# Three fused layers on one core: order of the last ten pairs on ScalarE, VectorE, GpSimd and TensorE

## The chip, the core and the metric

The kernel runs on one core of a Trainium2 chip. The metric is the device time of one execution, in microseconds (us). The kernel before took 1294.95 us (median of 3 runs, 1291.88 to 1295.78). One further execution was recorded by the hardware profiler: 1292.81 us in all, of which the profile's span covers 1291.0 us.

## The reference

The input is x, 2 sequences of 4096 rows of 192 numbers, so 8192 rows. Three layers follow each other:

```
attention-like:  w = softmax(weight) over 7 taps, per head;  x = causal 7-tap filter of x, 24 channels a head
first MLP:       h = x @ w_in (192 -> 2048);  g = max(0.01*h, h);  x = g @ w_out (2048 -> 192)
second MLP:      h = x @ w_in
                 P = a0 + a1*h + a2*h^2 + a3*h^3
                 Q = 1 + |b0|*|h| + |b1|*h^2
                 out = (P / (Q + 1e-6)) @ w_out
```

## The kernel before, in words

The 8192 rows are cut into 16 blocks of 512, and the 2048 hidden features of a block into 8 "pairs" of 2 x 128 features, so each MLP has 128 pairs. A hidden tile is 128 partitions x 1024 numbers: two features' tiles of 512 rows. TensorE works on numbers split in a high and a low part, so one up projection is 10 matmuls of 128x512 (`up`), and one down projection is 6 matmuls with the high part of the activation and 4 with the low part (`down`).

The first MLP runs LEAD = 10 pairs ahead of the second. `every_step` emits `step(n)` for n from -10 to 117, in which both MLPs have work, and then `tail(n)` for the last ten pairs of the second MLP, when the first has none left (TAIL = 118, PAIRS = 128). Here these ten are called p0 to p9 (p0 is pair 118). Each engine has a program of its own, written in this order by hand; engines meet only at semaphores, and each engine executes its instructions in order. Nothing is scheduled by a planner.

One pair of the second MLP passes through these operations (line of the kernel before, engine):

- up projection into PSUM, TensorE (L750)
- |h| into `rec` (`absolute`, L404), |b1|*|h| + |b0| into `den` (`slope`, L412), a3*h + a2 into `pol` (`first_power`, L419), all ScalarE
- `den * |h|`, GpSimd (`denominator`, L349)
- 1/sqrt(den + 1.000001), then its square, ScalarE (`reciprocal`, L425 and L428)
- two products that finish the cubic, VectorE (`polynomial`, L605, L607); in the last ten pairs they write back into the PSUM tile of h
- the quotient's high part (`quotient_hi`, L587), its product with the denominator (`product`, L593), and the residue (`residue`, L599), all VectorE
- the quotient's low part, residue times reciprocal, GpSimd (`quotient_lo`, L354); for p9 on VectorE (L660)
- down projection, TensorE (L760 to L762 with the high part, L769 and L770 with the low part)

In the last ten pairs three PSUM tiles take turns as the hidden tile (h2, h1, acc0), and three SBUF tiles as the denominator (den0, pol1, den1). Three tiles `rec` take turns all the time. So `absolute` and `slope` of pair n wait for the low quotient of pair n-3, which is the last to read their tiles, and TensorE's up projection of n waits for the residue of n-3. TAIL_MOVE and TAIL_OUT say at which of the ten steps the finished result of block 14 is copied from its accumulator (L480), and turned by 8 small matmuls (L716, L717) and copied for its way out (L438). TAIL_END is the step behind p9's at which block 15 leaves.

Of the kernel before, what the change touches and what calls it, by code (L numbers as in the profile page):

```python
# [31 lines left out]
LEAD = 10  # L32
LAG1 = 1
LAG2 = 2
LAG2_TAIL = 3
TAIL_MOVE, TAIL_OUT, TAIL_END = 5, 8, 3

CONV_AT, XT_AT, SPLIT_AT, FOLD_AT, OUT_AT = 7, 6, 7, 1, 2
CONV_1 = -4
# [6 lines left out]
def conv_mlp_mlp(nc: bass.Bass, x, weight, w_in1, w_out1, w_in2, w_out2, a, b, out):  # L46
    B, S, D = x.shape
# [10 lines left out]
    BLOCKS = B * S // COLS  # L58
    PER_SEQ = S // COLS
    PAIRS = BLOCKS * STEPS  # L60
    TAIL = PAIRS - LEAD
# [8 lines left out]
    with ExitStack() as ctx:  # L70
# [3 lines left out]
        def psum(name, shape):  # L74
            return ctx.enter_context(nc.psum_tensor(name, shape, F32))
# [40 lines left out]
        h1 = psum("h1", [P, 2, COLS])  # L116
        h2 = psum("h2", [P, 2, COLS])
        acc = [psum(f"acc{m}", [P, 2, COLS]) for m in range(2)]
# [17 lines left out]

        def out_ps(c):

            ps = acc[0] if c == BLOCKS - 2 else h1
            return ps[:, :, 0:2 * D]  # L140

        def moved_dve(c):

# [58 lines left out]
        def wait(eng, s, value):  # L202

            if value > 0:
                eng.wait_ge(s, value)
# [5 lines left out]
        def every_step(step, tail):  # L211

            for n in range(-LEAD, TAIL):
                step(n)
            for n in range(TAIL, PAIRS + TAIL_END + 1):
                tail(n)
# [35 lines left out]
        def den_of(n):  # L252

            return (den[0], pol[1], den[1])[(n - TAIL) % 3] if n >= TAIL else den[n % 2]

        def pol_of(n):

            return pol[0] if n >= TAIL else pol[n % 2]

        def pol_3_all(n):  # L260

            return hidden_2_all(n) if n >= TAIL else pol[n % 2][:, :]
# [63 lines left out]
        @block.gpsimd  # L326
        def _(pool):
            nc.gpsimd.memset(zero_halo[:, :], 0.0).then_inc(s_zero, 1)
            nc.gpsimd.memset(eye[:, :], 0.0).then_inc(s_eye, 1)
            nc.gpsimd.memset(modulo, 0.0).then_inc(s_modulo, 1)  # L330
            nc.gpsimd.memset(inside, 1.0).then_inc(s_inside, 1)
            pool.wait_ge(s_eye, 1)
            nc.gpsimd.affine_select(out=eye[:, :], in_=eye[:, :], compare_op=ALU.not_equal, fill=1.0, base=0,
                                    pattern=[[1, P]], channel_multiplier=-1).then_inc(s_eye, 1)
            pool.wait_ge(s_modulo, 1)
            nc.gpsimd.affine_select(out=modulo, in_=modulo, compare_op=ALU.not_equal, fill=1.0, base=0,
                                    pattern=[[0, CYC], [1, K]], channel_multiplier=-1).then_inc(s_modulo, 1)
            pool.wait_ge(s_inside, 1)
            nc.gpsimd.affine_select(out=inside, in_=inside, compare_op=ALU.is_ge, fill=0.0, base=1 - CT,
                                    pattern=[[1, CT]], channel_multiplier=1).then_inc(s_inside, 1)  # L340
            pool.wait_ge(s_inside, 2)
            nc.gpsimd.affine_select(out=inside, in_=inside, compare_op=ALU.is_ge, fill=0.0, base=CROWS - 1,
                                    pattern=[[-1, CT]], channel_multiplier=-1).then_inc(s_inside, 1)

            def denominator(n):
                pool.wait_ge(s_slope, n + 1)
                if n < TAIL:
                    wait(pool, s_res, n)
                nc.gpsimd.tensor_tensor(den_of(n)[:, :], den_of(n)[:, :], rec[n % RECS][:, :], ALU.mult).then_inc(s_den, 1)  # L349

            def quotient_lo(n):
                pool.wait_ge(s_res, n + 1)
                wait(pool, s_acc2, n - 1)
                nc.gpsimd.tensor_tensor(lo2[n % 2][:, :], den_of(n)[:, :], rec[n % RECS][:, :], ALU.mult).then_inc(s_lo2, 1)  # L354

            def step(n):
                if n >= 0:
                    denominator(n)
                if n >= 1:
                    quotient_lo(n - 1)  # L360

            def tail(n):
                if n == TAIL:
                    quotient_lo(TAIL - 1)
                if n < PAIRS:
                    denominator(n)
                if TAIL <= n - 2 < PAIRS - 1:
                    quotient_lo(n - 2)

            every_step(step, tail)  # L370

        @block.scalar
        def _(act):
# [24 lines left out]
            def absolute(n):  # L398
                if n == 0:
                    act.wait_ge(s_coef, 2)  # L400
                    act.wait_ge(s_wlo, 2 * PIECES)
                act.wait_ge(s_h2, n + 1)
                wait(act, s_lo2, n + 1 - RECS)
                nc.scalar.activation(rec[n % RECS][:, :], hidden_2_all(n), ACT.Abs).then_inc(s_abs, 1)  # L404
# [17 lines left out]
            def reciprocal(n):  # L422
                r = rec[n % RECS][:, :]
                act.wait_ge(s_den, n + 1)
                nc.scalar.activation(r, den_of(n)[:, :], ACT.Abs_reciprocal_sqrt,  # L425
                                     bias=one[:, 0:1]).then_inc(s_rsq, 1)
                act.wait_ge(s_rsq, n + 1)
                nc.scalar.activation(r, r, ACT.Square).then_inc(s_rec, 1)  # L428
# [6 lines left out]
            def out_copies(c):  # L435
                act.wait_ge(s_ot, c + 1)
                wait(act, s_stored, 16 * c)
                nc.scalar.activation(out_tok[:, :, :], out_ps(c), ACT.Copy).then_inc(s_ot_copy, 1)  # L438
# [36 lines left out]
            def tail(n):  # L475
                c = BLOCKS - 1
                if n == TAIL + TAIL_MOVE:
                    act.wait_ge(s_acc2, STEPS * c)
                    act.wait_ge(s_ot, c - 1)
                    nc.scalar.activation(out_cm[:, :, :], acc[1][:, :, :], ACT.Copy).then_inc(s_out_a, 1)  # L480
                if n == TAIL + TAIL_OUT:
                    out_copies(c - 1)
                if n < PAIRS:
                    absolute(n)
                    slope(n)
                    first_power(n)
                if n == TAIL:
                    split_x2(c)
                if TAIL <= n - 1 < PAIRS:
                    reciprocal(n - 1)  # L490
                if n == PAIRS + TAIL_END:
                    out_leaves(c)
                    act.wait_ge(s_ot, c + 1)
                    act.wait_ge(s_stored, 16 * c)
                    nc.scalar.activation(out_tok[:, 0, :], out_ps(c)[:, 0, :], ACT.Copy).then_inc(s_ot_copy, 1)
# [20 lines left out]
        def _(dve):  # L516
# [79 lines left out]
            def residue(n):  # L596
                k = n % 2
                dve.wait_ge(s_back, n + 1)
                V.scalar_tensor_tensor(den_of(n)[:, :], pol_3_all(n), coef_a[:, 0:1], den_of(n)[:, :],  # L599
                                       ALU.add, ALU.subtract).then_inc(s_res, 1)  # L600

            def polynomial(n):
                k = n % 2
                dve.wait_ge(s_lin, n + 1)
                V.tensor_tensor(pol_of(n)[:, :], pol_of(n)[:, :], hidden_2_all(n), ALU.mult).then_inc(s_pol2, 1)  # L605
                dve.wait_ge(s_pol2, n + 1)
                V.scalar_tensor_tensor(pol_3_all(n), pol_of(n)[:, :], coef_a[:, 1:2], hidden_2_all(n),  # L607
                                       ALU.add, ALU.mult).then_inc(s_pol, 1)
# [38 lines left out]
            def tail(n):  # L647
                c = BLOCKS - 1
                if n == TAIL + 1:
                    split_x2(c)  # L650
                if n < PAIRS:
                    polynomial(n)
                if TAIL <= n - 1 < PAIRS:
                    quotient_hi(n - 1)
                    product(n - 1)
                    residue(n - 1)
                if n == PAIRS:
                    dve.wait_ge(s_res, PAIRS)
                    dve.wait_ge(s_acc2, PAIRS - 2)
                    V.tensor_tensor(lo2[(PAIRS - 1) % 2][:, :], den_of(PAIRS - 1)[:, :], rec[(PAIRS - 1) % RECS][:, :],  # L660
                                    ALU.mult).then_inc(s_lo2_last, 1)
                if n == PAIRS + TAIL_END:
                    out_moves(c)
                    dve.wait_ge(s_ot, c + 1)
                    dve.wait_ge(s_stored, 16 * c)
                    V.tensor_copy(out_tok[:, 1, :], out_ps(c)[:, 1, :]).then_inc(s_ot_rest, 1)
# [14 lines left out]
        def _(pe):  # L681
# [205 lines left out]
            def tail(n):  # L887
# [19 lines left out]
                if n == TAIL + 1:  # L907
                    down_tail(TAIL - 2)
                    down_tail(TAIL - 1)
                if TAIL <= n - LAG2_TAIL < PAIRS:  # L910
                    down_tail(n - LAG2_TAIL)
                if n == PAIRS + TAIL_END:
# [45 lines left out]
```

## Time and profile before

| what | value |
|---|---|
| time, median of 3 runs | 1294.95 us |
| profiled execution / its span | 1292.81 / 1291.0 us |
| PE (TensorE) busy | 1253.8 us, 97% |
| DVE (VectorE) busy | 1040.7 us, 81% |
| ACT (ScalarE) busy | 1042.2 us, 81% |
| POOL (GpSimd) busy | 611.0 us, 47% |
| granted TensorE clock, mean | 0.986 |
| last stretch, from the first up projection without work of the first MLP | about 1203 us to the end |

The shares are a mean over the whole program. Over most of it TensorE is busy all the time; only in the last 85 us do its gaps open. How the engines stand to each other there is in the rows below.

### The profile page before, as it was taken

Reading aid. Unit: us, or ns where it says so; the run is one execution under the profiler, and the core shown is the slowest. Engines: PE = TensorE matmul, PEld = TensorE weight load, DVE = VectorE, ACT = ScalarE, POOL = GpSimd, SP = SyncE. Lnnn points to the kernel's source line nnn. Section 1 sums busy time; section 2 is a strip of 40 time slices with the busy share of each in tenths; the row PEclk is TensorE's granted clock in tenths of the full one; section 3 lists DMA queues with packets and bytes.
Section 4 is the critical chain, followed back from the end, with each engine's and each line's share of the span. In section 5 each row is a group of like instructions: output and inputs, shape, how many; then the busy total and the mean of one; then the engine's idle time right before and its main releaser. Section 6 shows DMA issues by size and latency. Waiting matters only on the chain.

```text
span 1291.0 us, 14902 instructions
## 1 busy us (share of the span) xinstructions
PE 1253.8 (97%) x5772; PEld 1032.4 (80%) x5772; DVE 1040.7 (81%) x903; ACT 1042.2 (81%) x1025; POOL 611.0 (47%) x267
## 2 busy tenths in 40 slices
PE   7989999999999999999999999999999999999876
PEld 5878888888888888888888888888888888878654
DVE  4568888888788878878788888888878887887886
ACT  5677888888888888888888888888888888888774
POOL 0034454454544554544545445445454455454663
PEclk8999999999999999999999999999999999999987
DMA  7200000000000000000000000000000000000000
GB/s 195 73 14 1 1 27 1 26 1 1 26 1 26 1 26 1 1 26 1 26 1 27 1 1 26 1 26 1 1 26 1 26 1 13 1 1 14 0 13 13
DMA packets 24180, 21.35 MB, mean 17 GB/s; under 512 B 1998, under 2 KB 23086, under 8 KB 24110
## 3 DMA queue, kind: packets, MB, share of 16 engines
q1 hardware_dynamic: 23806, 19.35, 5.1%
q10 hardware_dynamic: 304, 1.05, 0.3%
q8 instruction: 46, 0.75, 0.2%
q14 instruction: 24, 0.20, 0.1%
HBM read 14.09 MB, written 6.29 MB: 16 GB/s over the span
## 4 chain that ended last, share of the span: by engine, by line
PE 90%; POOL 3%; DVE 3%; issue 2%; ACT 1%; DMA 0%; SPq 0%; POOLq 0%; ACTq 0%; DVEq 0%
PE h L750 43%; PE acc L760 9%; PE acc L769 8%; PE acc L770 8%; PE acc L762 8%; PE acc L761 8%; PE h L690 2%; POOL lo L354 1%; POOL den L349 1%; PE h L717 1%; PE h L716 1%; POOL pol L349 1%; PE h L704 0%; PE h L705 0%; DVE den L593 0%
## 5 line engine op out<-in xcount | busy, mean ns | idle before, releaser
L750 PE MATMUL h<-xs,wa 128*128 128x512 f32 x2530 | 610.1, 392 | 11.3 <-DVE den L599 4.7
L349 POOL TENSOR_TENSOR den<-den,rec 128x1024 f32<-128x1024 f32 x125 | 300.9, 2407 | 655.6 <-DVE den L599 410.8
L750 PEld LDWEIGHTS h<-xs,wa 128*128 128x128 f32 x2530 | 476.1, 189 | 118.9 <-DVE pol L607 8.7
L354 POOL TENSOR_TENSOR lo<-den,rec 128x1024 fp32r<-128x1024 f32 x124 | 299.4, 2414 | 6.7 <-DVE den L599 6.7
L587 DVE SCALAR_TENSOR_TENSOR hi<-pol,coef_a,rec 128x1024 fp32r<-128x1024 f32 x118 | 151.6, 1284 | 113.0 <-issue 70.2
L769 PE MATMUL acc<-lo,wb 128*128 128x512 f32 x512 | 200.7, 392 | 8.4 <-POOL lo L354 7.4
L760 PE MATMUL acc<-hi,wb 128*128 128x512 f32 x512 | 204.7, 400 | 3.0 <-DVE xs L580 1.7
L404 ACT ACTIVATE rec<-h 128x1024 f32<-128x1024 f32 x125 | 128.4, 1027 | 93.2 <-PE h L750 86.4
L761 PE MATMUL acc<-hi,wb 128*128 128x512 f32 x512 | 200.5, 392 | 0.0
L762 PE MATMUL acc<-hi,wb 128*128 128x512 f32 x512 | 200.4, 391 | 0.0
L770 PE MATMUL acc<-lo,wb 128*128 128x512 f32 x512 | 200.0, 391 | 0.0
L605 DVE TENSOR_TENSOR pol<-pol,h 128x1024 f32<-128x1024 f32 x125 | 152.5, 1220 | 54.1 <-ACT pol L419 51.6
L613 DVE TENSOR_TENSOR lo<-h,hi 128x1024 fp32r<-128x1024 f32 x128 | 156.2, 1220 | 39.1 <-ACT hi L465 39.1
L461 ACT ACTIVATE h<-h 128x1024 f32<-128x1024 f32 x128 | 129.4, 1011 | 58.0 <-PE h L750 58.0
L425 ACT ACTIVATE rec<-den,one 128x1024 f32<-128x1024 f32 x125 | 143.7, 1150 | 38.5 <-POOL den L349 38.5
L412 ACT ACTIVATE den<-rec,coef_b 128x1024 f32<-128x1024 f32 x125 | 155.9, 1247 | 3.1
L593 DVE SCALAR_TENSOR_TENSOR den<-den,hi 128x1024 f32<-128x1024 f32 x125 | 154.2, 1233 | 4.3
L599 DVE SCALAR_TENSOR_TENSOR den<-pol,coef_a,den 128x1024 f32<-128x1024 f32 x118 | 151.6, 1285 | 4.1
L607 DVE SCALAR_TENSOR_TENSOR pol<-pol,coef_a,h 128x1024 f32<-128x1024 f32 x118 | 151.2, 1281 | 4.2
L419 ACT ACTIVATE pol<-h,coef_a 128x1024 f32<-128x1024 f32 x125 | 149.5, 1196 | 0.4
L428 ACT ACTIVATE rec<-rec 128x1024 f32<-128x1024 f32 x128 | 135.9, 1062 | 4.1
L465 ACT ACTIVATE hi<-h 128x1024 fp32r<-128x1024 f32 x128 | 131.6, 1028 | 8.5 <-PE acc L770 4.6
(113 smaller groups left out, 957.8 us busy)
## 6 DMA issues: line engine op xcount, KB each, us to landing
out<-out_tok SPq DMA_DIRECT2D x16, 384.0 KB, 2.8
x_tok<-in_x SPq DMA_DIRECT2D x64, 82.5 KB
rec<-in_moe_w_out SPq DMA_DIRECT2D x4, 384.0 KB, 4.1
x_tok<-in_x SPq DMA_DIRECT2D x16, 78.0 KB
pol<-in_moe_w_out SPq DMA_DIRECT2D x3, 384.0 KB, 4.0
den<-in_moe_w_in SPq DMA_DIRECT2D x2, 512.0 KB, 5.5
rec<-in_moe_w_in SPq DMA_DIRECT2D x4, 256.0 KB, 5.2
pol<-in_moe_w_in ACTq DMA_DIRECT2D x1, 512.0 KB, 5.1
```

What stands on the lines that cost most here:

```text
L349: nc.gpsimd.tensor_tensor(den_of(n)[:, :], den_of(n)[:, :], rec[n % RECS][:, :], ALU.mult).then_inc(s_den, 1)
L354: nc.gpsimd.tensor_tensor(lo2[n % 2][:, :], den_of(n)[:, :], rec[n % RECS][:, :], ALU.mult).then_inc(s_lo2, 1)
L412: nc.scalar.activation(den_of(n)[:, :], rec[n % RECS][:, :], ACT.Identity, scale=coef_b[:, 1:2], bias=coef_b[:, 0:1]).then_inc(s_slope, 1)
L593: V.scalar_tensor_tensor(den_of(n)[:, :], den_of(n)[:, :], 1.000001, hi2[k][:, :].bitcast(F32), ALU.add, ALU.mult).then_inc(s_back, 1)
L605: V.tensor_tensor(pol_of(n)[:, :], pol_of(n)[:, :], hidden_2_all(n), ALU.mult).then_inc(s_pol2, 1)
L613: V.tensor_tensor(lo1[k][:, :], hidden_1_all(m - LEAD), hi1[k][:, :].bitcast(F32), ALU.subtract).then_inc(s_lo1, 1)
L750: last = T.matmul(dst[:, half, :], lhs, xs[m][:, part, :], start=(j == 0), stop=(j == 4))
L760: T.matmul(acc[m][:, 0, :], w_hi, hi[:, cols], start=first and half == 0, stop=False)
L761: T.matmul(acc[m][:, 0, :], w_lo, hi[:, cols], start=False, stop=False)
L762: T.matmul(acc[m][:, 1, :], w_mix, hi[:, cols], start=first and half == 0, stop=False)
L769: T.matmul(acc[m][:, 0, :], w_hi, lo[:, cols], start=False, stop=stop)
L770: last = T.matmul(acc[m][:, 1, :], w_mix, lo[:, cols], start=False, stop=stop)
```

## The change

Only the last ten pairs are touched. The number and shape of all instructions stay; their order changes:

- ScalarE: `reciprocal(n-1)` stands ahead of `absolute(n)`, `slope(n)`, `first_power(n)`, and not behind them.
- VectorE: `quotient_hi`, `product`, `residue` of n-1 stand ahead of `polynomial(n)`.
- GpSimd: behind `denominator(n)` comes `quotient_lo(n-1)`, and not that of n-2. At the first of the ten steps this puts `denominator(118)` ahead of `quotient_lo(117)`.
- TensorE: behind the up projection of n comes the down projection of n-2 (LAG2_TAIL 2), and not that of n-3.
- The copies of blocks 14 and 15 come one step earlier (TAIL_MOVE 4, TAIL_OUT 7, TAIL_END 2). With TAIL_OUT 7 the hidden tile that is free there is h1, so `out_ps` loses its special case with acc0.

```
-LAG2_TAIL = 3
-TAIL_MOVE, TAIL_OUT, TAIL_END = 5, 8, 3
+LAG2_TAIL = 2
+TAIL_MOVE, TAIL_OUT, TAIL_END = 4, 7, 2
...
         def out_ps(c):
-            ps = acc[0] if c == BLOCKS - 2 else h1
-            return ps[:, :, 0:2 * D]
+            return h1[:, :, 0:2 * D]
...
 (GpSimd)    def tail(n):
-                if n == TAIL:
-                    quotient_lo(TAIL - 1)
                 if n < PAIRS:
                     denominator(n)
-                if TAIL <= n - 2 < PAIRS - 1:
-                    quotient_lo(n - 2)
+                if n - 1 < PAIRS - 1:
+                    quotient_lo(n - 1)
...
 (ScalarE)       if n == TAIL + TAIL_OUT:
                     out_copies(c - 1)
+                if TAIL <= n - 1 < PAIRS:
+                    reciprocal(n - 1)
                 if n < PAIRS:
                     absolute(n)
                     slope(n)
                     first_power(n)
                 if n == TAIL:
                     split_x2(c)
-                if TAIL <= n - 1 < PAIRS:
-                    reciprocal(n - 1)
...
 (VectorE)
-                if n < PAIRS:
-                    polynomial(n)
                 if TAIL <= n - 1 < PAIRS:
                     quotient_hi(n - 1)
                     product(n - 1)
                     residue(n - 1)
+                if n < PAIRS:
+                    polynomial(n)
```

ScalarE from p6 (hidden tile h2, reciprocal rec1, denominator den0) to p7 (h1, rec2, pol1), in the kernel before:

```order
L404 ACTIVATE rec1<-h2 128x1024
L412 ACTIVATE den0<-rec1,coef_b 128x1024
L419 ACTIVATE pol0<-h2,coef_a 128x1024
L425 ACTIVATE rec0<-den1,one 128x1024
L428 ACTIVATE rec0<-rec0 128x1024
L404 ACTIVATE rec2<-h1 128x1024
L412 ACTIVATE pol1<-rec2,coef_b 128x1024
```

The same place now, where the lines are three lower (L401 is `absolute`, L409 `slope`, L416 `first_power`, L422 and L425 `reciprocal`, L435 the copy of block 14):

```order
L401 ACTIVATE rec1<-h2 128x1024
L409 ACTIVATE den0<-rec1,coef_b 128x1024
L416 ACTIVATE pol0<-h2,coef_a 128x1024
L435 ACTIVATE out_tok<-h1 128x768
L422 ACTIVATE rec1<-den0,one 128x1024
L425 ACTIVATE rec1<-rec1 128x1024
```

Behind the first three instructions of p6 stood the reciprocal of p5 (rec0); now it is the reciprocal of p6 itself (rec1), with the copy of block 14 ahead of it.

GpSimd at its last rows, before (L349 `denominator`, L354 `quotient_lo`):

```order
L349 TENSOR_TENSOR den1<-den1,rec0 128x1024
L354 TENSOR_TENSOR lo2_0<-den0,rec1 128x1024
L349 TENSOR_TENSOR den0<-den0,rec1 128x1024
L354 TENSOR_TENSOR lo2_1<-pol1,rec2 128x1024
L354 TENSOR_TENSOR lo2_0<-den1,rec0 128x1024
```

And now (L348 `denominator`, L353 `quotient_lo`):

```order
L348 TENSOR_TENSOR den1<-den1,rec0 128x1024
L353 TENSOR_TENSOR lo2_1<-pol1,rec2 128x1024
L348 TENSOR_TENSOR den0<-den0,rec1 128x1024
L353 TENSOR_TENSOR lo2_0<-den1,rec0 128x1024
```

Between the denominators of p8 (den1) and p9 (den0) stood the low quotient of p6 (den0, rec1 of p6); now it is that of p7 (pol1, rec2). The low quotients of p7 and p8 stood both behind the last denominator; now only that of p8 does.

## Rows read from the trace of the kernel before

**Rows 1.** Stretches: us, busy (x instructions) by engine, granted clock, DMA share, GB/s.

```profile
1100.00:1198.00 98.00, 96.66 (x438) 79.58 (x437) 81.51 (x70) 81.05 (x79) 50.87 (x22) 1.00 0.02 5
...
1257.00:1265.00 8.00, 8.00 (x28) 6.37 (x27) 3.29 (x4) 5.10 (x5) 2.79 (x2) 0.73 0.03 11
```

**Rows 2.** Waits from 1205 us to the end: us in total, times, longest.

```profile
ACT rec L404 <- POOL lo L354: 7.6, 5, 1.7
```

**Rows 3.** GpSimd in order of time: start us, us, line, operation [idle before <-releaser].

```profile
1194.89 2.41 POOL L349 TENSOR_TENSOR den<-den,rec 128x1024 f32<-128x1024 f32 x1 [4.01 <-DVE den L599]
...
1214.45 2.46 POOL L349 TENSOR_TENSOR den<-den,rec 128x1024 f32<-128x1024 f32 x1 [3.40 <-ACT den L412]
...
1229.62 2.40 POOL L349 TENSOR_TENSOR pol<-pol,rec 128x1024 f32<-128x1024 f32 x1 [2.47 <-ACT pol L412]
1231.97 2.37 POOL L354 TENSOR_TENSOR lo<-den,rec 128x1024 fp32r<-128x1024 f32 x1
1236.82 2.40 POOL L349 TENSOR_TENSOR den<-den,rec 128x1024 f32<-128x1024 f32 x1 [2.47 <-ACT den L412]
...
1276.88 2.36 POOL L354 TENSOR_TENSOR lo<-den,rec 128x1024 fp32r<-128x1024 f32 x1 [2.76 <-DVE den L599]
```

**Rows 4.** ScalarE in order of time, from the last whole step on.

```profile
1197.33 1.16 ACT L425 ACTIVATE rec<-den,one 128x1024 f32<-128x1024 f32 x1 [0.28 <-POOL den L349]
1198.52 1.06 ACT L428 ACTIVATE rec<-rec 128x1024 f32<-128x1024 f32 x1
...
1205.34 1.03 ACT L433 ACTIVATE xs<-acc 128x1024 fp32r<-128x1024 f32 x1 [1.19 <-PE h L750]
...
1231.70 1.06 ACT L428 ACTIVATE rec<-rec 128x1024 f32<-128x1024 f32 x1
1232.67 1.01 ACT L480 ACTIVATE out_cm<-acc 128x1024 f32<-128x1024 f32 x1
1234.43 1.03 ACT L404 ACTIVATE rec<-acc 128x1024 f32<-128x1024 f32 x1 [0.76 <-POOL lo L354]
1235.49 1.24 ACT L412 ACTIVATE den<-rec,coef_b 128x1024 f32<-128x1024 f32 x1
1236.64 1.19 ACT L419 ACTIVATE pol<-acc,coef_a 128x1024 f32<-128x1024 f32 x1
...
1242.73 1.24 ACT L412 ACTIVATE den<-rec,coef_b 128x1024 f32<-128x1024 f32 x1
...
1254.32 0.79 ACT L438 ACTIVATE out_tok<-acc 128x768 f32<-128x768 f32 x1
...
1268.13 1.25 ACT L412 ACTIVATE den<-rec,coef_b 128x1024 f32<-128x1024 f32 x1
```

**Rows 5.** VectorE in order of time, from the last whole step on.

```profile
1199.66 1.29 DVE L587 SCALAR_TENSOR_TENSOR hi<-pol,coef_a,rec 128x1024 fp32r<-128x1024 f32 x1 [0.88 <-issue]
...
1200.98 1.23 DVE L593 SCALAR_TENSOR_TENSOR den<-den,hi 128x1024 f32<-128x1024 f32 x1
1202.25 1.28 DVE L599 SCALAR_TENSOR_TENSOR den<-pol,coef_a,den 128x1024 f32<-128x1024 f32 x1
...
1208.19 0.69 DVE L580 TENSOR_TENSOR xs<-acc,fold 64x512 fp32r<-64x512 f32 x1
...
1213.45 1.22 DVE L593 SCALAR_TENSOR_TENSOR den<-den,hi 128x1024 f32<-128x1024 f32 x1
...
1278.03 2.30 DVE L593 SCALAR_TENSOR_TENSOR den<-den,hi 128x1024 f32<-128x1024 f32 x1
...
1281.68 1.23 DVE L660 TENSOR_TENSOR lo<-den,rec 128x1024 fp32r<-128x1024 f32 x1
```

**Rows 6.** TensorE's up projections of p5, p7 and p8, in order of time.

```profile
1229.80 2.57 PE L750 MATMUL acc<-xs,wa 128*128 128x512 f32 x10 [1.41 <-DVE den L599]
...
1244.23 4.14 PE L750 MATMUL h<-xs,wa 128*128 128x512 f32 x10 [1.40 <-DVE pol L599]
...
1255.16 4.64 PE L750 MATMUL acc<-xs,wa 128*128 128x512 f32 x10 [2.34 <-ACT out_tok L438]
```

## The prediction

> **What bounds the kernel now.** I read the stretches first. While the first MLP still has work, TensorE is busy 96.66 of 98 us, and nothing there is touched [rows 1]. The change can act only in the last 85 us. For them I asked next who waits for whom: ScalarE's |h| waits five times for GpSimd's low quotient [rows 2]. That names a loop, and the timelines give its links, start to start. From slope to the denominator 1.33 us (1235.49 to 1236.82) [rows 3, 4]; from denominator to low quotient behind it 2.35 (1229.62 to 1231.97) [rows 3]; from low quotient of p2 to |h| of p5, which takes over its tile, 2.46 (1231.97 to 1234.43) [rows 3, 4]; from |h| to slope 1.06 [rows 4]. The sum is 7.20 us a pair, and slope to slope is 1242.73 - 1235.49 = 7.24 [rows 4]. So the last ten pairs are bound by this loop between ScalarE and GpSimd. A pair's 20 matmuls are not the bound: ten of them take 2.57 us at full clock [rows 6], 5.1 for twenty.
>
> **The old loop opens.** Where |h| of n now waits for the low quotient of n-3, this one was issued behind the denominator of n-2, not n-1, and so ended a pair earlier. That wait goes. What is late next is the reciprocal, since it now stands ahead of |h| of the next pair: slope(n), denominator(n), square root(n), square(n), |h|(n+1), slope(n+1). Links: 1.33; denominator to square root 2.44 (1194.89 to 1197.33) [rows 3, 4]; root to square 1.19, square to the next instruction 0.97, |h| to slope 1.06 [rows 4]. Sum 6.99. The new loop is only 0.2 us shorter than the old.
>
> **A port in the new loop.** The product (den times high quotient) is the one VectorE instruction in the ten pairs, with p9's low quotient, that reads two SBUF tiles; the others read a PSUM tile. Twice it overlaps GpSimd in this trace. At 1278.03 it took 2.30 us where others take 1.22, and GpSimd's operation ended at 1279.24: an overlap of 1.21 cost 1.08 [rows 3, 5]. At 1213.45 the product was first and ended at 1214.67; the denominator started at 1214.45 and took 2.46, against 2.40: an overlap of 0.22 cost 0.06 [rows 3, 5]. So the second one waits for the first, less about 0.15. In the old order a product began just as the low quotient ended. In the new one, counted from the start of square(n-1), the product starts at 1.14 + 1.32 [rows 4, 5] and ends at 3.68, and the denominator of n starts at 0.97 + 1.06 + 1.33 = 3.36: an overlap of 0.32, which costs 0.32 - 0.16 = 0.16 in every pair. I take 7.15 us for a pair; without this cost it is 6.99, with the whole overlap 7.31.
>
> The Trainium skill (SBUF — State Buffer, section Who interferes with whom) says that a VectorE instruction with two SBUF inputs and a GpSimd instruction that reads SBUF exclude each other, and that the later one blocks for the whole of the first. The row of 2.30 us agrees with that; the row of 2.46 shows less than its overlap. By that rule of the Trainium skill the period would be the 7.31 above; this is a rival below.
>
> **The start.** The split of the second MLP's input starts at 1205.34 as before, since it waits for the up projection of p1 [rows 4]. Then come root 1206.28 (0.94 on), square 1207.47, |h| of p1 1208.44, slope of p1 1209.50. VectorE is free from the last split at 1208.19 + 0.72 = 1208.91 [rows 5]; the high quotient of p0 starts there, its product is 1210.23 to 1211.45, and the denominator of p1 starts at 1210.83. Overlap 0.62, cost 0.46. So slope of p2 is at 1209.50 + 6.99 + 0.46 = 1216.95, and slope of p9 at 1216.95 + 7 x 7.15 = 1267.00. Before, it was at 1268.13 [rows 4]: 1.1 us gained over all the ten pairs.
>
> **The end.** From slope of p9: 1.33 to the denominator, 0.16 port, 2.44 to the root, 1.19, 1.14 to the high quotient, 1.32 to the product, 1.27 to the residue, 1.31 to p9's low quotient (1.28 plus a hand-over), 1.23 for it [rows 3 to 5]. That is 11.39: it ends at 1278.39. Before, it ended at 1281.68 + 1.23 = 1282.91 [rows 5]. The reciprocal of p9 no longer stands behind that of p8, and the low quotient of p8 is off GpSimd before the product of p9, so its 1.08 goes. Together -4.5 us. The four matmuls, copies and the transfer behind it are as before.
>
> **What eats some of it.** First, block 14's copies. The copy of the accumulator (1.01 us) now stands between first_power and square root of p3, in time in which ScalarE waits for GpSimd: from slope, first_power ends at 1.15 + 1.19 = 2.34, the denominator at 1.33 + 2.41 + 0.16 = 3.9. So it costs nothing, and so does the 0.79 of the other copy itself [rows 4]. But TensorE's up projection of p7 waits for the latter. Slope of p6 is at 1216.95 + 4 x 7.15 = 1245.55, first_power ends at 1247.9, the copy at 1248.7. The transposes are earlier: the low quotient of p4 ends about 1244.6, and 4 + 8 matmuls of at most 0.26 fit before 1247.9. Up projection of p7: at full clock 2.57 it ends at 1251.3, ahead of |h| of p7 at 1251.64. At low clock it takes 4.64 [rows 6] and ends at 1253.4: 1.7 late. At this very place the row of before shows 4.64 after a pause of 2.34 us, and 4.14 after one of 1.40; one after 1.41 kept 2.57 [rows 6]. (Clock levels 2.4 and 1.2 GHz; the granted mean was 0.73 in that stretch [rows 1].) TensorE will stand about 2 us before the low matmuls of p4 (7.15 less 20 x 0.26) and 1 us or more before p7. I take the low clock: +1.7. Second, ahead of the very last four matmuls there is now a pause of over 2 us: 4 x (0.46 - 0.26) = 0.8 if the clock falls, nothing if not; I take 0.4.
>
> In the other pairs a low clock is hidden: between the end of the low quotient of n-2 and |h| of n+1 lie 7.0 us, and 4 + 10 matmuls at low clock are 14 x 0.46 = 6.5.
>
> Hidden or without price: GpSimd has two operations, 4.8 us, in 7.15. VectorE has high quotient 1.32, product 1.27, residue 1.3, and the two of the cubic, estimated from these at 2.5, so 6.4 in 7.15; the cubic now ends about 0.7 us before the next high quotient, cover enough, but the thinnest. The denominator of p0 ahead of p-1's low quotient: that low quotient ends near 1208, its matmuls come at 1208.7. SP's output transfer of block 14 is earlier and off the path.
>
> **Sum.** -1.1 at slope of p9, -3.4 behind it, +1.7, +0.4: -2.4 us. Against the profiled execution (1292.81) this is 1290.4; the median of the runs is 2.1 us above that execution, and I carry the difference over: 1294.95 - 2.4 = 1292.5.
>
> **Rivals.**
> 1. The clock holds at p7 and at the end. For: one up projection kept 2.57 after 1.41 us of waiting. Against: the two rows that did not. -4.5 to -4.1, so 1290.6. Chance 0.20.
> 2. The port costs nothing in this order, because the product is first and nearly through. For: only 0.06 in the one such row. Against: the overlap is half as long again. 0.46 + 8 x 0.16 = 1.7 more; -4.1 with the clock's cost, -6.2 without, so 1289.5. Chance 0.12.
> 3. The denominator waits for the whole rest of the product. For: the 1.08 us of the product that came second. Against: the 0.06. 9 x 0.16 = 1.4 less, -1.0, so 1294.0. Chance 0.18. This is what the Trainium skill's rule above would give.
> 4. Slower: TensorE stays at low clock. A pair's 20 matmuls then take 20 x 0.46 = 9.3 us, 2.1 over the loop, and TensorE becomes the bound. For: it pauses 2 us once in every pair now, in one piece, where before there were two shorter pauses. Against: at low clock the pause vanishes within a pair, so that TensorE is busy without a break, as in the stretch whose granted clock is 1.00 [rows 1]. It decides from two pairs wholly at low clock on; at six of the eight it is 6 x 2.1 - 4.5 = +8, so 1303. Chance 0.08.
>
> My forecast as summed has the remaining 0.42. That the order does not change as said is excluded by the rows of the order shown with the change.
>
> 0.3% is 3.9 us, about what a measurement of this kernel tells from no change. Faster by more: rival 2 mostly, half of rival 1, some spread of the forecast: 0.28. Slower by more: rival 4, 0.08. Within: 0.64. Range 1288.5 to 1296.5: from rival 2 without the clock's cost to a part of rival 4 (or none of the gain plus the runs' own scatter of 2 us).
>
> **What would show it.** Slope of p2 to slope of p9 at 7.15 us apart; ScalarE's |h| never waiting for GpSimd's low quotient, its square root waiting for the denominator each time; denominators of 2.5 to 2.6 us, that of p1 near 2.85; product of p9 at 1.22; p7's up projection above 4 us and |h| of p7 some 1.7 us late. It is wrong if denominators stay at 2.40 (rival 2), if |h| waits for TensorE in several pairs (rival 4), or if VectorE's high quotient waits for its own cubic rather than for the square.

## The result and the profile after

The changed kernel takes 1289.30 us (median of 10 runs, 1287.27 to 1290.24); the kernel before takes 1292.57 us in the 10 runs that now stand beside it (1291.88 to 1297.35). The ratio is 0.9965, 95% interval 0.9955 to 0.9974: 4.5 us faster (3.4 to 5.8). (The ratio takes in all runs: the means are 1293.71 and 1289.07, while the medians lie only 3.3 us apart.) Forecast were 2.4 us and "within 0.3%", from the first three runs of the kernel before. The direction and most of the chain were right, the size was not.

The profiled execution of the changed kernel has a span of 1285.3 us, 5.7 less than before. The traces of this study reach the last ten pairs up to 3.3 us apart, though the instructions ahead of them are all but the same. So stretches are compared here from one event on that both have, ScalarE's split of the second MLP's input ("the split"), at 1205.34 before [rows 4] and 1204.98 after.

Waits after, from 1205 us to the end (engine and line that waited, who ended it: us in total, times, longest):

```profile
ACT rec L422 <- POOL den L348: 8.2, 6, 1.6
ACT rec L422 <- POOL pol L348: 5.3, 3, 2.0
```

ScalarE's wait for the low quotient [rows 2] is gone from the list; its square root waits for the denominator instead. GpSimd after, to be read against [rows 3], then ScalarE against [rows 4]:

```profile
1210.41 2.96 POOL L348 TENSOR_TENSOR pol<-pol,rec 128x1024 f32<-128x1024 f32 x1 [2.59 <-ACT pol L409]
...
1217.91 2.61 POOL L348 TENSOR_TENSOR den<-den,rec 128x1024 f32<-128x1024 f32 x1 [2.22 <-ACT den L409]
1220.48 2.41 POOL L353 TENSOR_TENSOR lo<-pol,rec 128x1024 fp32r<-128x1024 f32 x1
...
1232.25 2.63 POOL L348 TENSOR_TENSOR pol<-pol,rec 128x1024 f32<-128x1024 f32 x1 [2.22 <-ACT pol L409]
```

```profile
1204.98 1.03 ACT L430 ACTIVATE xs<-acc 128x1024 fp32r<-128x1024 f32 x1 [1.19 <-PE h L747]
...
1216.59 1.24 ACT L409 ACTIVATE den<-rec,coef_b 128x1024 f32<-128x1024 f32 x1
...
1223.75 1.25 ACT L409 ACTIVATE den<-rec,coef_b 128x1024 f32<-128x1024 f32 x1
...
1247.51 0.80 ACT L435 ACTIVATE out_tok<-h 128x768 f32<-128x768 f32 x1
...
1266.77 1.24 ACT L409 ACTIVATE den<-rec,coef_b 128x1024 f32<-128x1024 f32 x1
```

Slope to slope is 7.16 us (1216.59 to 1223.75), and p2 to p9 make 50.18 us, 7.17 a pair. The denominators of p2 to p9 take 2.60 to 2.64 us, that of p1 2.96 and that of p0 2.67. VectorE after [rows 5]:

```profile
1217.05 1.22 DVE L590 SCALAR_TENSOR_TENSOR pol<-pol,hi 128x1024 f32<-128x1024 f32 x1
...
1274.37 1.22 DVE L590 SCALAR_TENSOR_TENSOR den<-den,hi 128x1024 f32<-128x1024 f32 x1
...
1276.95 1.23 DVE L657 TENSOR_TENSOR lo<-den,rec 128x1024 fp32r<-128x1024 f32 x1
```

p9's product is back at 1.22 us from 2.30, and p9's low quotient ends at 1278.18, 73.20 us behind the split, where it was 77.57 before. TensorE after [rows 6]: the up projections of p6 and p7, the first of the low matmuls of p8 and of p9, then three rows of the transposes at the very end.

```profile
1239.12 3.08 PE L747 MATMUL h<-xs,wa 128*128 128x512 f32 x10
...
1248.36 2.56 PE L747 MATMUL h<-xs,wa 128*128 128x512 f32 x10 [1.58 <-ACT out_tok L435]
...
1273.06 0.80 PE L766 MATMUL acc<-lo,wb 128*128 128x512 f32 x1 [3.24 <-POOL lo L353]
...
1278.23 0.51 PE L766 MATMUL acc<-lo,wb 128*128 128x512 f32 x1 [0.54 <-DVE lo L657]
...
1280.60 0.28 PE L713 MATMUL h<-eye,out_cm 128*128 128x128 f32 x1
1280.72 0.33 PE L714 MATMUL h<-eye,out_cm 128*128 128x64 f32 x2
1280.89 0.28 PE L713 MATMUL h<-eye,out_cm 128*128 128x128 f32 x1
```

The same two places of the kernel before are the row of 4.64 us in [rows 6] and these:

```profile
1285.45 0.42 PE L716 MATMUL h<-eye,out_cm 128*128 128x128 f32 x1
1285.66 0.53 PE L717 MATMUL h<-eye,out_cm 128*128 128x64 f32 x2
1285.98 0.42 PE L716 MATMUL h<-eye,out_cm 128*128 128x128 f32 x1
```

Block 14's copy is followed by an up projection at full clock (2.56 us), and one piece of the last transposes follows the other every 0.29 us where before it was 0.53. From the end of p9's low quotient to the last copy's start it is 3.48 us (1278.18 to 1281.66), before 4.39 (1282.91 to 1287.30).

### The profile page after: what moved, and what is told of

Its sections match the earlier page's. It is cut to its first block, busy times and chain, and to the rows that moved or that the text cites. A ratio compares the mean times of both kernels' runs of the same rounds, so it can differ in the third digit from the quotient of the medians.

```text
span 1285.3 us, 14902 instructions
## 1 busy us (share of the span) xinstructions
PE 1250.5 (97%) x5772; PEld 1029.9 (80%) x5772; DVE 1040.1 (81%) x903; ACT 1043.0 (81%) x1025; POOL 613.7 (48%) x267
## 4 chain that ended last, share of the span: by engine, by line
PE 88%; POOL 5%; DVE 3%; issue 2%; ACT 2%; DMA 0%; SPq 0%; POOLq 0%; DVEq 0%; ACTq 0%
PE h L747 42%; PE acc L766 8%; PE acc L757 8%; PE acc L767 8%; PE acc L759 8%; PE acc L758 8%; POOL den L348 2%; POOL lo L353 2%; PE h L687 2%; PE h L714 1%; POOL pol L348 1%; DVE hi L584 1%; DVE den L596 1%; DVE den L590 1%; PE h L713 1%
## 5 line engine op out<-in xcount | busy, mean ns | idle before, releaser
L348 POOL TENSOR_TENSOR den<-den,rec 128x1024 f32<-128x1024 f32 x125 | 302.7, 2421 | 651.6 <-DVE den L596 410.8
L353 POOL TENSOR_TENSOR lo<-den,rec 128x1024 fp32r<-128x1024 f32 x124 | 299.2, 2413 | 0.0
L401 ACT ACTIVATE rec<-h 128x1024 f32<-128x1024 f32 x125 | 128.3, 1027 | 83.6 <-PE h L747 83.6
L422 ACT ACTIVATE rec<-den,one 128x1024 f32<-128x1024 f32 x125 | 143.8, 1151 | 46.9 <-POOL den L348 46.9
L409 ACT ACTIVATE den<-rec,coef_b 128x1024 f32<-128x1024 f32 x125 | 156.0, 1248 | 3.1
L416 ACT ACTIVATE pol<-h,coef_a 128x1024 f32<-128x1024 f32 x125 | 149.7, 1197 | 0.4
L425 ACT ACTIVATE rec<-rec 128x1024 f32<-128x1024 f32 x128 | 136.0, 1062 | 4.1
```

## The experiments

Each was run beside the kernel before on the same chip (its medians there: 1292.57 to 1293.97 us). Where two changed kernels are compared, it is by their ratios to it. Code cuts are shortened. "Split to copy" is the time from the split to the start of the very last copy on ScalarE in the profiled execution, which leaves out what happens ahead of the ten pairs; it is one execution, where the median is of 5 to 12.

| kernel | median us | ratio to before (95%) | split to copy us |
|---|---|---|---|
| before | 1292.57 | 1 | 81.96 |
| changed | 1289.30 | 0.9965 (0.9955 to 0.9974) | 76.68 |
| changed, one more execution | 1287.17 | | 76.65 |
| changed, ScalarE and VectorE alone | 1300.45 | 1.0053 (1.0039 to 1.0067) | 87.71 |
| changed, GpSimd and TensorE alone | 1303.07 | 1.0068 (1.0051 to 1.0084) | 93.13 |
| changed, product off the port | 1286.28 | 0.9947 (0.9933 to 0.9961) | 74.34 |
| before, four tiles | 1288.46 | 0.9964 (0.9952 to 0.9977) | 78.69 |
| before, TensorE kept busy | 1289.25 | 0.9973 (0.9963 to 0.9983) | 78.57 |
| changed, kept busy, zeros by VectorE | 1292.46 | 0.9996 (0.9987 to 1.0005) | 80.92 |
| changed, kept busy, zeros by ScalarE | 1287.52 | 0.9958 (0.9946 to 0.9970) | 76.79 |
| changed, VectorE shifted | 1292.76 | 0.9997 (0.9988 to 1.0007) | 79.45 |
| before, kept busy at p8 alone | 1292.11 | 0.9985 (0.9977 to 0.9994) | 79.72 |
| four tiles, kept busy | 1285.68 | 0.9935 (0.9923 to 0.9948) | 72.78 |
| the same, last three pairs in the new order | 1284.98 | 0.9933 (0.9920 to 0.9946) | 73.44 |

**A second trace of the changed kernel.**

> The changed kernel once more, for a second trace. Theory (the chain is fixed by the order, TensorE's clock varies from execution to execution): slope of p2 to slope of p9 again 50.2 us within 0.3, unless p7's up projection falls to low clock, which would put 1.7 us between p6 and p7. Rival: the 7.17 was chance.

Slope of p2 is at 1216.63 and that of p9 at 1266.77, 50.14 us; p7's up projection took 2.60 behind a pause of 1.60 us. The chain repeats to 0.05 us, and p7 kept its clock in this trace too.

**ScalarE and VectorE alone, and GpSimd and TensorE alone.**

```
ScalarE and VectorE alone: the changed kernel, but
-LAG2_TAIL = 2;  TAIL_MOVE, TAIL_OUT, TAIL_END = 4, 7, 2
+LAG2_TAIL = 3;  TAIL_MOVE, TAIL_OUT, TAIL_END = 5, 8, 3      (out_ps as before)
-                if n - 1 < PAIRS - 1:
-                    quotient_lo(n - 1)
+                if TAIL <= n - 2 < PAIRS - 1:
+                    quotient_lo(n - 2)
GpSimd and TensorE alone: the kernel before, with the opposite edit
```

> The new order on ScalarE and VectorE alone; GpSimd's low quotient and TensorE's down projection stay one pair further (n-2, n-3), copies of block 14 as before. Theory (the ten pairs are a loop; its links decide): |h| of n+1 waits again for the low quotient behind denominator(n), so the loop is back at 7.2 to 7.35 us a pair and slope of p9 is later than in the changed kernel by 1 to 2 us; behind slope of p9 some 12.5 us to the end of p9's low quotient, since the low quotient of p8 holds up the product again. Against the kernel before -2.5 (if TensorE's clock holds at p8) to +1.5 us. Rival (the gain is the reciprocal of p9 coming early, nothing else): -3 to -4 us, as the changed kernel.

> GpSimd's low quotient and TensorE's down projection one pair nearer and the copies one step earlier; ScalarE and VectorE in the old order. Theory: the low quotient of n-1 now waits for a residue that VectorE makes only behind the cubic of n, and the denominator of n+1 and TensorE's up projection wait behind it: pairs of 7.3 and 8.4 us in turn, slower than before by 3 to 7 us. Rival (the parts are independent and each brings some of the gain): 1 to 2 us faster than before.

Both halves alone make the kernel slower, by about 7 and 9 us, and more than expected; the rivals fall. In the first, the loop was back as said (|h| waits for the low quotient, 1.1 us a pair), but at 8.17 us a pair and not 7.2 to 7.35. The rows show why, GpSimd first, then VectorE:

```profile
1260.21 2.35 POOL L349 TENSOR_TENSOR pol<-pol,rec 128x1024 f32<-128x1024 f32 x1 [2.47 <-ACT pol L412]
1262.52 3.39 POOL L354 TENSOR_TENSOR lo<-den,rec 128x1024 fp32r<-128x1024 f32 x1
```

```profile
1260.63 3.02 DVE L593 SCALAR_TENSOR_TENSOR den<-den,hi 128x1024 f32<-128x1024 f32 x1
```

The product starts 0.42 us behind the denominator, waits for its end and takes 3.02; the low quotient, issued at 1262.52, then waits for the product's end (1263.65) and takes 3.39. The port is paid twice in a pair. In the other kernel the up projection of p3 starts at 1221.36, behind the down projection of p0; that waits for GpSimd's low quotient of p0 (1217.08 to 1219.44), which in turn waits for a residue that VectorE, in its old order, makes no earlier than before. This up projection and those of p5 and p9 also run at low clock (3.9 to 4.1 us). From p2 on, slope to slope is 11.0 to 13.9 and 5.4 to 6.3 us in turn. So neither half of the change brings anything by itself.

**The port.**

```
-  V.scalar_tensor_tensor(den_of(n)[:, :], den_of(n)[:, :], 1.000001, hi2[k][:, :].bitcast(F32), ...)
+  src = hidden_2_all(n) if n >= TAIL else den_of(n)[:, :]
+  V.scalar_tensor_tensor(den_of(n)[:, :], src, 1.000001, hi2[k][:, :].bitcast(F32), ...)
```

This kernel leaves the denominator out of the product.

> The changed kernel, but in the last ten pairs the product takes the hidden PSUM tile in place of the denominator tile as its first input (this part of the result is left out), so that it reads one SBUF tile and not two. Theory (port between VectorE and GpSimd): the ten denominators fall from 2.60-2.96 to 2.40 us, slope to slope from 7.17 to 6.98, span 1.8 us shorter than the changed kernel's. Rival (the denominator is longer for another reason, such as its short wait or ScalarE writing beside it): it stays at 2.6 and the time with it.

```profile
1211.84 2.41 POOL L348 TENSOR_TENSOR pol<-pol,rec 128x1024 f32<-128x1024 f32 x1 [2.60 <-ACT pol L409]
...
1218.79 2.39 POOL L348 TENSOR_TENSOR den<-den,rec 128x1024 f32<-128x1024 f32 x1 [2.22 <-ACT den L409]
...
1232.68 2.41 POOL L348 TENSOR_TENSOR pol<-pol,rec 128x1024 f32<-128x1024 f32 x1 [2.21 <-ACT pol L409]
```

The denominators of p1 to p9 are back at 2.37 to 2.42 us (p0's, which meets the product of the pair ahead of it, left as it was, stays at 2.67); slope of p2 to slope of p9 is 48.60 us, 6.94 a pair; split to copy is 2.3 us shorter. The rival is out: with one SBUF input less on VectorE, GpSimd's denominator is 0.2 us faster in every pair from p2 on. The port costs the changed kernel about 2 us.

**Four tiles.** (Two tiles that are dead by then give the space.)

```
+  rec_of(n) = (rec[1], rec[2], rec[0], rec3)[(n - TAIL) % 4]     for n >= TAIL
+  den_of(n) = (den[0], pol[1], den[1], den3)[(n - TAIL) % 4]
-  absolute, slope: wait for the low quotient of n - 3
+  absolute, slope: wait for the low quotient of n - 4            (from TAIL + 3 on)
```

> The kernel before with a fourth tile for the reciprocal and a fourth for the denominator in the last ten pairs (in the space of two tiles that are dead by then), so that |h| and slope of n wait for the low quotient of n-4, not n-3. Theory (the old loop is closed by the reuse of these tiles): ScalarE's |h| no longer waits for GpSimd, slope to slope falls from 7.2 to about 6.3, where VectorE's five operations are the bound; p9's low quotient ends 5 to 6 us earlier, more if TensorE's clock holds. Rival (another link, the three hidden tiles, holds the pairs apart): slope to slope stays above 7.

Both theories are half right. |h| no longer waits for GpSimd, but from p2 to p7 slope to slope is 8.16, 5.42, 8.56, 5.42 and 8.52 us, 7.2 in the mean. The rows of TensorE point to the cause, which a later kernel (four tiles, kept busy) tests:

```profile
1232.34 4.14 PE L759 MATMUL acc<-xs,wa 128*128 128x512 f32 x10 [1.39 <-DVE den L608]
1238.59 2.53 PE L759 MATMUL h<-xs,wa 128*128 128x512 f32 x10
...
1246.33 4.10 PE L759 MATMUL h<-xs,wa 128*128 128x512 f32 x10 [1.41 <-DVE den L608]
```

From p3 to p7 every up projection that follows a wait for a residue runs at 4.1 us, the one behind it at 2.5. The time fell by 4.7 us all the same (0.9964); in the trace, split to copy fell by 3.3. The traced execution is the slowest of its twelve (1293.45 us, lowest 1286.58), so this trace may show more low clock than most have.

**TensorE kept busy.** This asks directly what the clock is worth.

```
+  def fill(count):
+      for _ in range(count):
+          T.matmul(acc[1][:, 0, :], wa[1][:, 0, 0:P], lo1[0][:, 0:COLS], start=False, stop=False)   # lo1[0] holds zeros
...
+  fill(counts by pair)    ahead of up(n), ahead of down's low part, behind transpose_out(c - 1)
```

> The kernel before, with extra 128x512 matmuls (83 in all, each adding the product with a tile of zeros to the accumulator) in TensorE's pauses of the last ten pairs, each pause filled a little short; VectorE makes the zeros in a pause of its own. Theory (3 to 4 of the 4.5 us between the kernels are TensorE's low clock after pauses of before, at p8's up projection and at the last transposes): p8's up projection takes 2.6 us and not 4.6, the last transposes 1.4 and not 2.3, and the time falls by 3 to 4 us, to within 1.5 us of the changed kernel. Rival (the gain is the order of the ten pairs): no change against before, or slower.

```profile
1257.17 2.57 PE L754 MATMUL acc<-xs,wa 128*128 128x512 f32 x10 [0.24 <-ACT out_tok L439]
```

```profile
1245.00:1255.00 10.00, 9.92 (x49) 7.42 (x48) 8.01 (x7) 8.23 (x8) 6.50 (x3) 1.00 0.00 0
1255.00:1265.00 10.00, 9.76 (x43) 7.73 (x42) 7.28 (x7) 7.25 (x8) 5.85 (x4) 1.00 0.13 41
1265.00:1275.00 10.00, 9.44 (x40) 7.16 (x39) 8.92 (x8) 7.88 (x8) 6.70 (x3) 1.00 0.00 0
```

With those behind the transposes it has 92 extra matmuls. The granted clock (the value behind the five engines) is 1.00 in these stretches and in the others from 1205 us on; p8's up projection takes 2.57 us, the last transposes 1.4. With its old order the kernel before becomes 3.5 us faster (2.2 to 4.8); split to copy falls from 81.96 to 78.57. The theory holds.

> The kernel before with extra matmuls only around p8's transposes (6 ahead, 9 behind). Theory (of the clock's share, 2 us lie in p8's up projection alone): it takes 2.6 us, and |h| of p8 comes 2 us earlier; time -2 us, and -1 more where the last transposes keep the clock. Rival (the clock is lost over many small pauses, p8's is not special): less than 1 us.

```profile
1217.82 4.11 PE L753 MATMUL h<-xs,wa 128*128 128x512 f32 x10 [4.11 <-DVE den L602]
...
1257.15 2.56 PE L753 MATMUL acc<-xs,wa 128*128 128x512 f32 x10 [0.21 <-ACT out_tok L439]
```

p8's up projection took 2.56 us, slope of p7 to slope of p8 8.87 us where it was 10.94, and the last transposes kept their clock, though nothing was added near them; 1.9 us faster (0.8 to 3.0). Slope of p8 came 53.80 us behind the split where it was 55.55, 1.75 earlier and not 2.07, since p3's up projection took 4.11 in this trace and 3.91 in that of before. (p5's fell to 4.15 as well, without delaying a slope.) So 2.1 of the clock's 3.4 us lie at p8's up projection alone.

> The changed kernel with such extra matmuls in its pauses (91 in all). Theory: its low spells (p3, p6, the low parts of p8) lie in slack, so slope to slope stays 7.17 and the time within 1 us of the changed kernel, the whole distance to before_busy being that of the order, 1 to 1.5 us. Rival (the clock costs the changed kernel too): 1.5 to 3 us faster than it.

This one missed: level with the kernel before, some 4 us slower than the changed one. TensorE has a small part in it (p9's up projection still fell to 4.03 us, and |h| waited 0.5 for it; p7's stood up to 0.4 behind the matmuls added after the transposes). The main cause is VectorE:

```profile
1203.90 2.88 DVE L649 TENSOR_TENSOR lo<-xs 128x512 fp32r<-128x512 f32 x1
...
1219.81 2.11 DVE L591 SCALAR_TENSOR_TENSOR pol<-pol,hi 128x1024 f32<-128x1024 f32 x1
...
1227.05 2.15 DVE L591 SCALAR_TENSOR_TENSOR den<-den,hi 128x1024 f32<-128x1024 f32 x1
```

VectorE's making of the zeros reads two SBUF inputs, met the denominator of p0 (1203.57 to 1206.24) at the port and took 2.88 us. From there VectorE was late. The products of p1 to p5 came second to the denominator and took 2.1 us, and slope to slope was 7.25. VectorE cannot make this good by itself: with such a product its five instructions fill the pair, 7.24 us from high quotient to high quotient (1218.49 to 1225.73) without a pause. Two kernels take this apart. In one the zeros are made by ScalarE (and no matmuls are added behind the transposes); in the other there are no extra matmuls at all, only the VectorE instruction:

```
after_busy2:  nc.scalar.activation(lo1[0][:, 0:COLS], xs[0][:, 0, :], ACT.Copy, scale=0.0)       at n == TAIL
after_shift:  V.tensor_tensor(lo1[0][:, 0:COLS], xs[0][:, 0, :], xs[0][:, 0, :], ALU.subtract)   at n == TAIL
```

> The changed kernel with extra matmuls in its pauses again, the zeros made by ScalarE ahead of the input's split, not by VectorE, and none behind the transposes of block 14. Theory (the clock costs the changed kernel nothing; after_busy was slow because VectorE came late and its products then stood behind the denominators at the port): products 1.22 us, denominators 2.6, slope to slope 7.17, time within 1 us of the changed kernel. Rival (the extra matmuls themselves cost it): 3 us slower than it, as after_busy.

> The changed kernel with one more VectorE subtraction (128x512, two SBUF inputs, its result unused) ahead of p0's cubic and no extra matmuls. Theory (the port gives the turn to whoever starts first, so that one late start repeats in every pair): products of 2.1 us and denominators of 2.4 in all pairs, low quotients behind the residue, slope to slope 7.25, p9's low quotient 2 to 3 us later than in the changed kernel. Rival (the delay of 1 to 2 us is made good within a pair or two): products back at 1.22 from p2 on, less than 1 us lost.

```profile
1221.03 2.08 DVE L590 SCALAR_TENSOR_TENSOR pol<-pol,hi 128x1024 f32<-128x1024 f32 x1
...
1242.62 2.46 DVE L590 SCALAR_TENSOR_TENSOR pol<-pol,hi 128x1024 f32<-128x1024 f32 x1
...
1257.38 1.23 DVE L590 SCALAR_TENSOR_TENSOR den<-den,hi 128x1024 f32<-128x1024 f32 x1
```

With the zeros made on ScalarE, the products take 1.23 us, slope to slope is 7.17, and split to copy is 76.79 against 76.68: in these traces the changed kernel gains nothing from a full clock (in the runs 0.9958 against 0.9965, with overlapping intervals). Its low spells lie in slack. The shifted kernel is as slow as the kernel before (0.9997): one late start is kept from p0 to p5 (products 1.92 to 2.46 us). It ended at p6: p7's up projection stands behind block 14's copy, slope of p7 came 10.1 us behind that of p6, and in that time VectorE caught up. From p6 on the products take 1.23 again, which neither theory had.

```profile
1246.47 2.36 POOL L353 TENSOR_TENSOR lo<-pol,rec 128x1024 fp32r<-128x1024 f32 x1 [2.48 <-DVE pol L596]
1248.89 0.72 PE L769 MATMUL acc<-lo,wb 128*128 128x512 f32 x1 [2.73 <-POOL lo L353]
1252.83 0.81 ACT L435 ACTIVATE out_tok<-h 128x768 f32<-128x768 f32 x1 [2.74 <-PE h L717]
1253.69 2.57 PE L750 MATMUL h<-xs,wa 128*128 128x512 f32 x10 [0.90 <-ACT out_tok L435]
```

These rows show where the late VectorE costs time. Up to slope of p6 the shifted kernel is level with the changed one (40.22 us behind the split, 40.29 there), since its denominator of p1 is not held up at the port. Then p4's low quotient, which waits for the late residue, holds up the low matmuls of p4, behind them the transposes and the copy of block 14, and so p7's up projection: slope of p7 is 50.35 us behind the split against 47.44. That is the whole loss of 2.8 us in split to copy. About half of it, by estimate, is low clock in this trace: from the first low matmul of p4 to the end of the transposes it is 3.9 us (1248.89 to 1252.79), in the changed kernel 2.3 (1244.44 to 1246.77). The lost turn at the port is dear where other work stands behind the low quotient, not in the period.

**The best version.**

> The kernel before with four tiles each (as before_four) and with extra matmuls in the pauses (77 in all; none ahead of p5, where the accumulator changes blocks). Theory (before_four's pairs of 8.5 and 5.4 us in turn come from an up projection at low clock behind each pause for a residue): up projections of 2.5 us, slope to slope about 6.3, span 8 us below the kernel before. Rival (the pause itself, the wait for the residue of n-3, is what costs, whatever the clock): slope to slope stays near 7.2, time as before_four.

> The best version so far (four tiles each, TensorE kept busy), with the changed kernel's order on ScalarE and VectorE for the last three pairs only: reciprocal and quotient of p6 to p9 first. Theory: the end behind slope of p9 shrinks by 2.5 to 3.5 us, the pairs p7 to p9 grow by 0.8 each; 0.5 to 1 us below four_busy. Rival (a product meets the low quotient at the port): level with it or slower.

Four tiles with TensorE kept busy: up projections of 2.43 to 2.60 us, slope to slope from p3 to p7 6.24, 6.33, 6.08 and 6.33; split to copy 72.78. It is 8.4 us faster than the kernel before (6.7 to 10.0) and about 3.9 faster than the changed one. So the alternating pairs of the four tiles came from the clock, and the pauses by themselves cost little. The new order in its last three pairs brought nothing that can be told (0.9933 against 0.9935). Slope of p9 came 1.1 us later. From there to the end of p9's low quotient 1.6 us went and not 2.5 to 3.5, and to the last copy only 0.4 (19.12 to 18.69 us). Products met GpSimd at the port again (2.36, 2.08 and 1.82 us), the low quotients behind them took 3.4, and TensorE, which ran at low clock meanwhile, came to p9's low matmuls only 1.3 us after their input was ready:

```profile
1269.95 0.63 PE L787 MATMUL acc<-lo,wb 128*128 128x512 f32 x1
...
1277.61 0.39 PE L787 MATMUL acc<-lo,wb 128*128 128x512 f32 x1
```

## Why the prediction was wrong

Step by step, from the split on:

- The old loop and its opening: right. The low quotient's wait is gone, the square root's is there, as said.
- The port: right in place, and in size but for a few hundredths. Denominators of 2.5 to 2.6 us were forecast, 2.85 for p1; measured 2.60 to 2.64 and 2.96. The pair was forecast at 7.15 and measured 7.17. Of the rivals, "the port costs nothing" is refuted by the kernel with the product off the port. "Whole exclusion" (7.31 a pair) is not what the rows show, 0.21 us for an overlap of 0.36; but the rule of the Trainium skill (SBUF — State Buffer, section Who interferes with whom) that the later one blocks is what the row of 3.02 us shows: 1.80 us longer for an overlap of 1.93.
- Slope of p9: forecast 61.66 us behind the split (1267.00 less 1205.34), measured 61.79.
- The end of the quotient: p9's low quotient forecast to end 73.05 behind the split, measured 73.20.
- **The step that failed is "I take the low clock: +1.7"**, with its smaller fellow "I take 0.4". p7's up projection took 2.56 and 2.60 us in two traces, not 4.64. It did so behind a pause of 1.58 us and one of 0.88 (1.60 and 2.35 in the second trace), where rows of before have 4.14 behind 1.40. The pauses were foreseen about rightly, and yet the clock did not fall: I had read its fall off the length of the last pause, from three rows that do not order themselves by it. The last four matmuls kept full clock as well (about 0.4 us each). The pause of over 2 us that the forecast put ahead of them was 0.54: the ten matmuls in front of it ran at low clock (0.63 us each) behind a pause of 3.24 us and filled it, and the clock was up again by their end.
- **And the sentence "the four matmuls, copies and the transfer behind it are as before"**: they were 0.9 us shorter, since the last transposes of before ran at low clock, which its rows show (0.53 us a piece).

With those three terms as measured, the sum is -4.5 + 0 + 0 - 0.9 = -5.4 us; split to copy fell by 5.28. The ratio of the runs gives 4.5 (3.4 to 5.8). So what happened at p7 and at the end is rival 1 ("the clock holds"), which the forecast gave 0.20. That 4.5 is also that rival's price is in part luck: it lacks the 0.9 us of the transposes. In rival 4, 20 x 0.46 is 9.2 and not 9.3, which changes nothing.

What the forecast did not see is where the gain lies. Its loop of 7.24 us explains only 50.7 of the 55.0 us from slope of p2 to slope of p9 before; 3.7 of the rest lie between p7 and p8, behind block 14's copy and the up projection of 4.64 us:

```profile
1249.95 1.24 ACT L412 ACTIVATE pol<-rec,coef_b 128x1024 f32<-128x1024 f32 x1
...
1260.89 1.25 ACT L412 ACTIVATE den<-rec,coef_b 128x1024 f32<-128x1024 f32 x1
```

Kept at full clock, the kernel before has 78.57 us from split to copy and the changed one 76.79: in these two traces the order by itself is worth 1.8 us. (The ratios, 0.9973 and 0.9958, say 1.9 us, but their intervals overlap.) The remaining 3.4 to 3.5 of 5.3 are low clock that the kernel before pays on its critical chain (2 us at p8's up projection, 0.9 in the last transposes, the rest in small parts) and the changed one does not. My sum of -1.1 for slope of p9 held this already (kept busy, the kernel before has it 60.25 us behind the split and not 62.79), and I then took most of it back by assuming the same fall at p7. At full clock the new order is 1.6 us later at slope of p9 (61.83 against 60.25), since its first pairs are longer, and gains 3.4 behind it, which is the -3.4 of the sum.

Left open: why p7 keeps the clock and p8 of before did not. The two pauses ahead of p8's were 0.79 and 2.34 us, those ahead of p7's 0.88 and 1.58, or 2.35 and 1.60; the experiments show what the clock costs, not what makes it fall.

## What to carry to other kernels

Where an engine's granted clock changes in the stretch at hand, price a reordering at both levels at each place where the critical chain passes through that engine, and look in the old trace for what it already loses there; a kernel with cheap extra matmuls in the pauses measures that share in one run. When several engines hand one item round, write the loop down link by link, start to start: here it forecast the period to 0.02 us, and halves of such a change can each be worse than none. Two engines that share a port can settle into who comes first, and here one late instruction decided this for six rounds; look for its price where other work queues behind the late result.

## What was not expected of the hardware

- VectorE and GpSimd blocked each other in turn: with the product 0.42 us behind GpSimd's start, product and next low quotient took 3.02 and 3.39 us against 1.22 and 2.38 alone.
- Blocking by a product in front cost GpSimd less than the overlap: 0.21 us for 0.36, and 0.56 for 0.70 at p1.
- A VectorE instruction of 128x512 with both inputs the same SBUF tile took 2.88 us beside a running GpSimd instruction; the like with one PSUM input took 0.69 (the split's).
- 85 extra matmuls in the last 80 us left the changed kernel's time as it was (0.9958 against 0.9965; split to copy within 0.1 us), with the granted clock at 1.00 (0.98 in the last 10 us).
- The clock fell behind a pause of 1.40 us (up projection 4.14 us) and held behind one of 1.60 (2.60 us).
